# Searching the 32 largest scores over 288 folded columns instead of 576, in an attention kernel with two layers of experts

## The diff under test

For each row the keys are split in two halves a and b of 288. The kernel subtracts keys in SBUF beforehand, so that the matmuls of the columns of a give a-b instead; those of b come first, unchanged. ScalarE takes relu(a-b) and relu(b-a), each over 288 columns of both heads of a pair, and GpSimd forms the smaller one b - relu(b-a), the larger one b + relu(a-b), and a itself, which is the smaller one plus relu(a-b). Every column then has one larger and one smaller score; of the 32 largest scores at most 16 are among the smaller ones. VectorE searches the larger ones to rank 32 (4 `max`, 3 `match_replace`) and the smaller ones to rank 16 (2 and 1), over 288 columns each, and finds the threshold from the two sorted lists by a `min` and a maximum. The mask is no longer a comparison and a product on GpSimd: ScalarE makes relu(threshold - score), scaled by 2^80, GpSimd subtracts it from the exponential, and the relu in ScalarE's copy of the turned rows sets what is below zero to zero. The first pair is folded by VectorE. The lags grow (AV_LAG 6 to 8), the experts beside the attention start at step 42, V is loaded from SyncE's queue, and `keep_dense` has 3 products a step where it had 5.

```diff
+BIG = 2.0 ** 80
...
+    KR = HS % P
+    TOP, LOW_TOP = 32, 16
...
-        top8 = keys[1].take("top8", [P, 8, 4, 8])
+        tops = keys[1].take("tops", [P, 8, TOP + LOW_TOP])
+        thr = keys[1].take("thr", [P, 8])
...
-        work = rings.take("work", [P, 2, S])
         ex = rings.take("ex", [P, 4, S])
+        folds = [rings.take("fold0", [P, 2, 2, HS])]
...
-        att = a_mid.take("att", [P, 3, S])
         attT = a_mid.take("attT", [P, 2, KC, P])
+        folds += [a_mid.take(f"fold{i}", [P, 2, 2, HS]) for i in (1, 2)]
...
-        LAST = P
-        RING, EXR, ATR = 8, 4, 3
-        EXP_LAG, TR_LAG, AV_LAG = 2, 5, 6
+        SUMS = slice(P, P + W)
+        RING, EXR, FOLDS = 8, 4, 3
+        EXP_LAG, SHORT_LAG, TR_LAG, AV_LAG = 5, 6, 7, 8
+        PAIRS = HEADS // 2
+        ON_DVE = HEADS - 2
+        KEY_REST, KEY_FIRST = 2, (0, 1, 3, 4)
+        LESS = {3: 0, 4: 1, SPLIT + 3: SPLIT + 1, SPLIT + 4: SPLIT + 2}
         STEPS = HEADS + AV_LAG
...
+            if t == KEY_REST:
+                return [(b, slice(2 * KR * b, 2 * KR * (b + 1))) for b in range(B)]
+            return [(key_rows(t)[0], slice(0, P))]
+
+        def key_rows(t):
+
+            b, i = (0, KEY_FIRST.index(t)) if t in KEY_FIRST else (1, t - SPLIT - 1)
+            return b, (HS, HS + P, 0, P)[i]
+
+        def key_columns(ap, t):
+
+            if t == KEY_REST:
+                return ap.rearrange("p a (two s) -> p a two s", two=2)[:, :, :, HS - KR:HS]
+            start = key_rows(t)[1]
+            return ap[:, :, start:start + P]
+
+        def key_turned(t, src):
+            turned = four(bank[:, key_bank(t), :])[:, :, src]
+            return turned.rearrange("p a (two s) -> p a two s", two=2) if t == KEY_REST else turned
 
         def pair_half(p):
 
-            return p - p % 2, slice(p % 2 * HS, (p % 2 + 1) * HS)
...
-            return p - p % 2, slice(p % 2 * HS, (p % 2 + 1) * HS)
+            return p - p % 2, slice(HS, S) if p % 2 == 0 else slice(0, HS)
+
+        def fold_of(k):
+            return folds[k % FOLDS]
...
+            def load_key(t):
+                if t != KEY_REST:
+                    b, start = key_rows(t)
+                    sp.dma_start(k_raw[:, t], heads(k, b, start, P)).then_inc(k_loaded[t], 16)
+                    return
+                sp.wait_ge(rest_cleared, 1)
+                for b in range(B):
+                    for i in range(2):
+                        o = (2 * b + i) * KR
+                        sp.dma_start(k_raw[o:o + KR, t], heads(k, b, (i + 1) * HS - KR, KR)).then_inc(k_loaded[t], 16)
+                    o = 2 * b * KR
+                    sp.dma_start(k_rest[o:o + KR], heads(k, b, S - KR, KR)).then_inc(k_loaded[t], 16)
 
             def load_q(t):
...
+            for t in (SPLIT + 3, SPLIT + 4):
+                pool.wait_ge(k_loaded[t], 16)
+                pool.wait_ge(k_loaded[LESS[t]], 16)
+                nc.gpsimd.tensor_tensor(k_raw[:, t], k_raw[:, t], k_raw[:, LESS[t]], ALU.subtract).then_inc(k_less, 1)
...
+            def fold_least(k):
+
+                pool.wait_ge(sc_copied, 2 * k + 2)
+                r = 2 * k % RING
+                nc.gpsimd.tensor_tensor(fold_of(k)[:, :, 1, :], sc[:, r:r + 2, HS:S], fold_of(k)[:, :, 1, :], ALU.subtract).then_inc(folded, 1)
+
+            def fold_other(k):
+                pool.wait_ge(folded, 3 * k + 1)
+                r = 2 * k % RING
+                nc.gpsimd.tensor_tensor(sc[:, r:r + 2, 0:HS], fold_of(k)[:, :, 1, :], fold_of(k)[:, :, 0, :], ALU.add).then_inc(folded, 1)
+
+            def fold_most(k):
+                r = 2 * k % RING
+                pool.wait_ge(folded, 3 * k + 2)
+                nc.gpsimd.tensor_tensor(fold_of(k)[:, :, 0, :], sc[:, r:r + 2, HS:S], fold_of(k)[:, :, 0, :], ALU.add).then_inc(folded, 1)
+
             def mask(g):
-                pool.wait_ge(thr_found, g + 1)
-                if g >= ATR:
-                    pool.wait_ge(attT_made, g - ATR + 1)
-                nc.gpsimd.tensor_scalar(att[:, g % ATR, :], sc[:, g % RING, :], top8[:, g % RING, 3, 7:8], None, ALU.is_ge).then_inc(keep_made, 1)
-                pool.wait_ge(keep_made, g + 1)
                 pool.wait_ge(ex_made, g + 1)
-                nc.gpsimd.tensor_tensor(att[:, g % ATR, :], att[:, g % ATR, :], ex[:, g % EXR, :], ALU.mult).then_inc(att_made, 1)
+                pool.wait_ge(short_made, g + 1)
+                nc.gpsimd.tensor_tensor(ex[:, g % EXR, :], ex[:, g % EXR, :], sc[:, g % RING, :], ALU.subtract).then_inc(masked, 1)
...
-            for g in range(HEADS - 2):
-                if g % H == 0 and g // H + 1 < T:
-                    split_q(g // H + 1)
+            for k in range(1, FOLDS):
+                pool.wait_ge(folded, 3 * k)
+                fold_least(k)
+                fold_other(k)
+                fold_most(k)
+                if k == 1:
+                    split_q(1)
+            for g in range(ON_DVE):
+                k = g // 2 + FOLDS
+                if g % H == H // 2 and (g + H // 2) // H + 1 < T:
+                    split_q((g + H // 2) // H + 1)
                 mask(g)
+                if k < PAIRS:
+                    if g % 2 == 0:
+                        fold_least(k)
+                        fold_other(k)
+                    else:
+                        fold_most(k)
...
             def copy_scores(p):
+
                 g, cols = pair_half(p)
+                k, made, scale = g // 2, bank[:, score_bank(p):score_bank(p) + 2, 0:HS], BIG * float(D) ** -0.5
                 act.wait_ge(sc_made, p + 1)
-                if p == g and g >= RING:
-                    act.wait_ge(att_made, g + 1 - RING + 1)
-                nc.scalar.activation(sc[:, g % RING:g % RING + 2, cols], bank[:, score_bank(p):score_bank(p) + 2, 0:HS],
-                                     ACT.Copy, scale=float(D) ** -0.5).then_inc(sc_copied, 1)
+                if p == g:
+                    if g >= RING:
+                        act.wait_ge(masked, g + 1 - RING + 1)
+                    nc.scalar.activation(sc[:, g % RING:g % RING + 2, cols], made, ACT.Copy, scale=scale).then_inc(sc_copied, 1)
+                    return
+                if k >= FOLDS:
+                    act.wait_ge(thr_found, k - FOLDS + 1)
+                nc.scalar.activation(fold_of(k)[:, :, 1, :], made, ACT.Relu, scale=-scale)
+                nc.scalar.activation(fold_of(k)[:, :, 0, :], made, ACT.Relu, scale=scale).then_inc(sc_copied, 1)
 
             def exponent(g):
-                act.wait_ge(max_found, g + 1)
+                act.wait_ge(folded, 3 * (g // 2) + 3)
+                act.wait_ge(neg_made, g // 2 + 1)
                 if g >= EXR:
-                    act.wait_ge(att_made, g - EXR + 1)
-                nc.scalar.activation(negmax[:, g % RING:g % RING + 1], top8[:, g % RING, 0, 0:1], ACT.Copy, scale=-1.0).then_inc(neg_made, 1)
-                act.wait_ge(neg_made, g + 1)
-                nc.scalar.activation(ex[:, g % EXR, :], sc[:, g % RING, :], ACT.Exp, bias=negmax[:, g % RING:g % RING + 1]).then_inc(ex_made, 1)
+                    act.wait_ge(attT_made, g - EXR + 1)
+                nc.scalar.activation(ex[:, g % EXR, :], sc[:, g % RING, :], ACT.Exp, bias=negmax[:, g % RING:g % RING + 1], scale=1 / BIG).then_inc(ex_made, 1)
+
+            def fall_short(g):
+
+                act.wait_ge(thr_found, g // 2 + 1)
+                act.wait_ge(ex_made, g + 1)
+                nc.scalar.activation(sc[:, g % RING, :], sc[:, g % RING, :], ACT.Relu, bias=thr[:, g % RING:g % RING + 1], scale=-1.0).then_inc(short_made, 1)
 
             def copy_attT(g):
                 act.wait_ge(attT_made, g + 1)
                 if g >= 2:
                     act.wait_ge(av_made, g - 1)
                 whole, sums = head_banks(g)
-                nc.scalar.activation(attT[:, g % 2, 0:KC - 1, :].rearrange("p c q -> p (c q)"), bank[:, whole, :], ACT.Copy)
-                nc.scalar.activation(attT[:, g % 2, KC - 1, :], bank[:, sums, LAST:LAST + P], ACT.Copy).then_inc(attT_copied, 1)
+                turned = bank[:, whole:sums + 1, :].rearrange("p b w -> p (b w)")[:, 0:KC * P]
+                nc.scalar.activation(attT[:, g % 2].rearrange("p c q -> p (c q)"), turned, ACT.Relu).then_inc(attT_copied, 1)
...
+            def subtract_keys(t):
+                dve.wait_ge(k_loaded[t], 32 * 3 if t == KEY_REST else 16)
+                if t == KEY_REST:
+                    nc.vector.tensor_tensor(k_raw[:, t], k_raw[:, t], k_rest[:, :, :], ALU.subtract).then_inc(k_diff, 1)
+                    return
+                dve.wait_ge(k_loaded[LESS[t]], 16)
+                nc.vector.tensor_tensor(k_raw[:, t], k_raw[:, t], k_raw[:, LESS[t]], ALU.subtract).then_inc(k_diff, 1)
+
+            def fold_first():
+
+                dve.wait_ge(sc_copied, 2)
+                least, most, b_half = fold_of(0)[:, :, 1, :], fold_of(0)[:, :, 0, :], sc[:, 0:2, HS:S]
```

(146 more changed lines are left out.)

59 lines of the change are left out of this document (26 added, 33 removed).

## What the kernel has to compute

```python
def _attn_ref(q, k, v):                       # q, k, v: (2, 8, 576, 64) float32
    scores = 1.0 / np.sqrt(D) * np.matmul(q, k.transpose(0, 1, 3, 2))
    kth = np.partition(scores, -32, axis=-1)[..., -32:-31]
    scores = np.where(scores >= kth, scores, -1000000000.0)
    scores = scores - np.max(scores, axis=-1, keepdims=True)
    attn = np.exp(scores)
    attn = attn / (np.sum(attn, axis=-1, keepdims=True) + 1e-09)
    return np.matmul(attn, v).astype(np.float32)

def reference(...):
    attn_out = _attn_ref(q, k, v)
    x = attn_out.transpose(0, 2, 1, 3).reshape(1152, 512)
    x = _moe_ref(x, ...)    # argmax over 8 experts per token, 512 -> 1024 -> 512 with relu
    return _moe2_ref(x, ...)  # 4 experts, every token through all of them, weighted sum
```

## Baseline

| | before |
|---|---|
| time, median of 3 (lowest, highest) | 897.88 us (897.32, 898.22) |
| the profiled execution's own span | 893.6 us |
| VectorE busy, slices 2 to 17 of 40 | 9 tenths or more in each |
| VectorE, whole span | 545.6 us (61%) |
| TensorE, whole span | 854.3 us (96%) |
| ScalarE / GpSimd, whole span | 341.9 us (38%) / 301.5 us (34%) |
| first `max` starts, last `max` of the last pair ends | 15.27 us, 376.93 us |
| one ScalarE pass over 128x576 (copy of scores, L820) | 645 ns |
| chain that ended last | TensorE 54%, VectorE 40% |

### Its profile

The page is one execution under the profiler, slowest core; times in us unless marked ns, Lnnn a source line. Parts: engine busy times, 40 slices in busy tenths (PEclk is TensorE's granted clock), DMA queues, the critical chain, the costliest instruction groups (busy, mean ns, idle before and its releaser), DMA issues.

```text
span 893.6 us, 13581 instructions
## 1 busy us (share of the span) xinstructions
PE 854.3 (96%) x4884; PEld 714.9 (80%) x4884; DVE 545.6 (61%) x1083; ACT 341.9 (38%) x726; POOL 301.5 (34%) x253
## 2 busy tenths in 40 slices
PE   7799999967999999989999999999999999999998
PEld 6588888855676766657777999899898999899886
DVE  5999999999999999963562542342141422332111
ACT  5455656544765656533654322222030311122010
POOL 7976767657676869512111300000000000000000
PEclk9599999996999999999999999999999999999999
DMA  9320000032354554137390700211011200000001
GB/s 205 104 95 13 25 13 13 14 133 88 123 207 135 213 159 143 65 121 268 135 321 34 271 1 1 95 39 57 0 48 48 94 0 0 0 0 0 35 23 47
DMA packets 49394, 75.60 MB, mean 85 GB/s; under 512 B 24624, under 2 KB 24624, under 8 KB 49328
## 3 DMA queue, kind: packets, MB, share of 16 engines
q1 hardware_dynamic: 43088, 60.62, 20.0%
q0 software_dynamic: 4160, 13.63, 5.0%
q10 hardware_dynamic: 2080, 0.52, 0.3%
HBM read 63.49 MB, written 11.27 MB: 84 GB/s over the span
## 4 chain that ended last, share of the span: by engine, by line
PE 54%; DVE 40%; issue 3%; ACT 2%; DMA 1%; ACTq 0%; SPq 0%; DVEq 0%
DVE work L1141 18%; PE bank L1558 17%; PE bank L1560 17%; PE bank L1559 17%; DVE top L1146 14%; DVE top L1132 5%; PE bank L1553 2%; ACT w2h L922 1%; ACT w1h L922 1%; DMA k_raw<-in_k_dram 1%; PE bank L1619 0%; DVE kTl L1093 0%; DVE w2l L1383 0%; DVE den L1159 0%; DVE x_cur L1174 0%
## 5 line engine op out<-in xcount | busy, mean ns | idle before, releaser
L1146 DVE MAX8 top<-work 128x8 f32<-128x576 f32 x216 | 152.3, 743 | 0.0
L681 POOL TENSOR_SCALAR att<-sc,top 128x576 f32<-128x576 f32 x70 | 120.8, 1726 | 81.2 <-DVE top L1146 80.5
L1495 DVE SCALAR_TENSOR_TENSOR hT<-bank,hT 128x384 fp32r<-128x384 f32 x96 | 52.7, 557 | 126.1 <-ACT hT L1044 125.7
L1558 PE MATMUL bank<-xT,w1h 128*128 128x384 f32 x384 | 128.8, 335 | 0.6 <-issue 0.6
L1560 PE MATMUL bank<-xT,w1h 128*128 128x384 f32 x384 | 128.4, 334 | 0.0
L1559 PE MATMUL bank<-xT,w1l 128*128 128x384 f32 x384 | 128.3, 334 | 0.0
L1044 ACT ACTIVATE hT<-bank 128x384 fp32r<-128x384 f32 x96 | 46.9, 492 | 194.5 <-PE bank L1560 194.5
L1560 PE MATMUL bank<-w2l,hT 128*128 128x512 f32 x288 | 112.2, 390 | 0.0
L1559 PE MATMUL bank<-w2h,hT 128*128 128x512 f32 x288 | 112.2, 390 | 0.0
L1558 PE MATMUL bank<-w2h,hT 128*128 128x512 f32 x288 | 112.1, 389 | 0.0
L1141 DVE MATCH_REPLACE8 work<-top,work 128x576 f32<-128x576 f32 x144 | 106.4, 744 | 0.0
(11 more groups left out here) (278 smaller groups left out, 1447.5 us busy)
## 6 DMA issues: line engine op xcount, KB each, us to landing
w_raw<-in_moe_w_dram SPq DMA_DIRECT2D x92, 512.0 KB, 6.1
q_raw<-in_q_dram SPq DMA_DIRECT2D x18, 128.0 KB, 3.2
v_one<-in_v_dram POOLq DMA_DIRECT2D x18, 128.0 KB, 5.1
out_dram<-x_tok SPq DMA_DIRECT2D x9, 256.0 KB, 2.0
y_dram<-zero POOLq DMA_DIRECT2D x2, 1024.0 KB, 6.7
w_early<-in_moe_w_dram SPq DMA_DIRECT2D x4, 512.0 KB, 7.9
y_dram<-b_ys POOLq DMA_DIRECT2D x7, 256.0 KB, 5.3
k_raw<-in_k_dram SPq DMA_DIRECT2D x6, 256.0 KB, 5.1
```

What stands on the lines that cost most here:

```text
L681: nc.gpsimd.tensor_scalar(att[:, g % ATR, :], sc[:, g % RING, :], top8[:, g % RING, 3, 7:8], None, ALU.is_ge).then_inc(keep_made, 1)
L1146: nxt = nc.vector.max(out=top8[:, g % RING, i + 1, :], in_=work[:, j, :])
L1495: nc.vector.scalar_tensor_tensor(out=hTl(b)[:, f, :], in0=bank[:, HB + f % 4, 0:BW], scalar=0.0, in1=f32(hTh(b)[:, f, :]), op0=ALU.max, op ...
L1558: nc.tensor.matmul(dst, high_lhs, high_rhs, start=start, stop=False)
```

## A guess before measuring

VectorE was taken to bound the kernel until 377 us, with other engines close. Pairs save 27 and 12 us, the start costs 6 and imperfect overlap 3: net 30 us less, likeliest 868 us, 8 in 10 between 849 and 889.

## Measured

Change in run time: +6.0%.

| | before | changed |
|---|---|---|
| median | 897.76 us | 950.91 us |
| lowest, highest | 897.32, 898.22 | 949.96, 951.52 |
| ratio (95% interval) | | 1.0599 (1.0581 to 1.0617) |
| span of the profiled execution | 893.6 us | 949.3 us |

The account below looks back on a forecast made before the run.

Parts of the forecast that it names:

- the pairs were to save 39 us: Searches: 21 pairs save 1.3 us each (27 us), 15 pairs beside the experts 0.8 us each (12 us).
- VectorE bounds the kernel before, with 10.05 us a pair: Until 377 us VectorE searches without a gap: `max` and `match_replace` make 9.7 of a pair's 10.05 us.
- The shorter searches take 0.36 and 0.43 us, 7.8 us a pair: VectorE's twelve `max` and eight `match_replace` over half the columns take about 0.36 and 0.43 us, 7.8 a pair.
- The small operations add 0.5 us: On VectorE the negative maximum, the `min` and the last maximum add 0.5 us to a pair.
- VectorE's pace of 8.65 us a pair holds up to step 42: Up to step 42, with two filling products a step fewer on TensorE, VectorE's 8.65 us sets the pair.
- the waits between four nearly full engines hold it at 9.2 us after that: Beside the experts, TensorE's order and waits between four full engines hold a pair at about 9.2 us.
- strongest way to the other side: Folding waits behind GpSimd's masks, masks behind ScalarE: a pair costs 10.2 us, the kernel 908 us; slower had chance 0.10.
- The start costs 6 us: Before the first search, key differences, the relus and three folding passes cost some 6 us more.
- After the last search the work is the same: Behind the last search the forecast expected the same work as before.
- Too much work on GpSimd: Follow-up rival: GpSimd's five passes a pair are the limit; cutting two folds gives 870 to 900 us; no chance given.
- A slower TensorE clock or too little filling: Follow-up rival: TensorE's lower clock sets the step; 5 filling products restore 0.97 and give under 935 us; no chance given.

Follow-up runs that it names:

- 890.3 us version: Masks-first kernel with queries loaded ahead of V (899.8 us), its min made a reduction and negative maximum moved to ScalarE: 890.3 us, ratio 0.9933.

## Afterwards

### Why the prediction was wrong

It said 868 us, 30 us faster; the time was 950.9 us, 53 us slower. **The main cause is a ring of waits that the change closed between ScalarE, GpSimd and TensorE.** The mask of a head now needs a relu of ScalarE that stood last in ScalarE's step, behind a copy that waits for TensorE's transposes of the head before, which wait for that head's mask. One turn takes 4.61 us of the changed kernel's trace, and no two of its 70 masks on GpSimd start less than 4.60 us apart. Other work of ScalarE and GpSimd, and later the experts' work on TensorE, lengthen the turn, so that a pair took 10.99 us. Moving the relu forward in ScalarE's list, with no work added or taken, brought 950.9 us down to 921.8, and masks then often followed one another after 2.94 to 2.99 us. What was left was a second ring: ScalarE's copy of scores waited for a mask that stood behind GpSimd's folding passes, and these for ScalarE. Letting GpSimd do both masks of a pair ahead of its three folding passes, with the relu first of all in a step, brought it to 902.6 us. That is 48 of the 53 us, by order alone.

In the forecast's terms: the pairs were to save 39 us and cost 34, and that is 73 of the 86 us by which its sum and the profiled executions differ. Work behind the last search, put at nothing, came to 14.4 us.

Point by point:

- *VectorE bounds the kernel before, with 10.05 us a pair.* Right as far as it went, but how near the next limit stood was underrated. With all searches of the kernel before run over half their columns it took 884.9 us instead of 896.5: TensorE, busy 98 us from 200 to 300 us, stood right behind, filled with products that nobody reads. With 3 such products a step instead of 5 it took 861.2 us (the kernel before with 3 products alone: 895.7). So a halving that costs nothing to prepare is worth 35 us, and the forecast wanted 30 after paying for the folding.
- *The shorter searches take 0.36 and 0.43 us, 7.8 us a pair.* Right: four `max` in a row took 1.52 us, and a `match_replace` with its load 0.43.
- *The small operations add 0.5 us.* Their sizes were right only with GpSimd idle (163 to 174 ns for the `min`, 141 to 154 for the negative maximum). From 100 to 400 us of the changed kernel they took 532 and 327 ns on average, as they waited for GpSimd's passes, and with both masks first 853 and 323. In the changed kernel this cost nothing: with both replaced a pair still took 10.99 us. With the rings open and the second tile of queries loaded ahead of V, replacing them brought 899.8 us down to 890.3.
- *VectorE's pace of 8.65 us a pair holds up to step 42, and the waits between four nearly full engines hold it at 9.2 us after that.* This is the step that failed: the first 21 pairs took 10.48 us each and the last 15 took 11.71. The engines' work was added up well (GpSimd's pass was 1.41 us as put), but whether four engines fit into 9 us is not a matter of their sums: it depends on who waits for whom and where in each list. The order of one turn stands in the diff, and the turn as measured, 4.61 us a head, makes 9.2 us a pair, above the 8.65 before any other work. The sum also entered VectorE's saving as 1.3 us a pair where 10.05 less 8.65 is 1.4, which makes 2 us. The forecast had named the thing as its strongest way to the other side, "a pair costs the round of all of them, 10.2 us", with 908 us and a chance of 10%. So the mechanism was seen and its price was not: the round was 0.8 us a pair longer than that, and it should have been the main case.
- *The start costs 6 us.* 7.3 us until the first search.
- *After the last search the work is the same.* This put at nothing what became 14.4 us. The masks trail the searches by more, 10.7 us where it was 1.9, and there they follow one another at the ring's turn of 5.65 us. The rest took 5.6 us longer. Part of this is TensorE's granted clock, 0.76 on average over the 20 us from 428 us (a mixture of 1.2 and 2.4 GHz) where it had been 0.91 in the 20 us from 378 us; before it, TensorE had waited for masks. The same six matmuls with expert weights just before the next experts took 4.65 us instead of 2.82. How much of the 5.6 us this makes was not tested by a run of its own. It isn't peculiar to the closed ring: with both rings open the rest took 518.6 us and in the 890.3 us version 523.1, where the kernel before had 514.8.

Two rivals fell, one of them in part. Too much work on GpSimd: with two of three folding passes cut to 8 columns the attention ended 15 us earlier, where 90 would have been due, and the masks still came no closer than 4.60 us. A slower TensorE clock or too little filling: with 5 products for 3 the granted clock from 100 to 200 us was 1.00 instead of 0.94, GpSimd and VectorE did no more in that stretch, and the kernel took 954.1 us. From 200 to 300 us the clock stayed at 0.86 in both and came back to 0.98 when both rings were open; how much of the loss there went by way of the clock wasn't separated.

Even with the rings and these waits gone, at 890.3 us, the kernel stays 22 us above the forecast: a pair took 9.48 us on average where the sum had 8.96, and what follows the last search took 10 us more than before.

### What to carry to other kernels

When a change gives an operation of one engine's step to another, write down the ring before adding up busy times: follow one unit from engine to engine until the same engine's next unit, with the place of every operation in its list, and compare the sum with the step that is hoped for. Put the operation that others wait for first in its engine's step. And before halving what bounds a kernel, look at what is second, here 5% behind and partly filled with work that does nothing.

### What the runs showed of the hardware that was not expected

A VectorE operation on 32 elements a row took up to 4.5 us in the run with only the relu moved (shortest 165 ns) while GpSimd's passes ran one behind the other, and 853 ns on average with both masks of a pair first. In the changed kernel the 20 of its 36 that started with GpSimd idle took 163 to 174 ns, and the other 16 took 931 ns on average. Only some kinds were hit: `tensor_tensor` with two inputs in SBUF and `tensor_scalar` (323 ns on average, shortest 140), but not `max` (440 ns on average, longest 463) nor `tensor_reduce` (166 ns). The same minima as a `tensor_reduce` took 200 to 227 ns in the changed kernel with that edit. The Trainium skill, SBUF — State Buffer, section "Who interferes with whom", says that a VectorE instruction with two SBUF inputs contends with a GpSimd instruction that reads SBUF, and one with a single input outside the two-port modes does not; the runs agree, with these numbers, for `tensor_tensor`, `max` and `tensor_reduce`. Whether `tensor_scalar`, which has one input and was hit all the same, ran in a two-port mode no run here shows. A wait can outlast one GpSimd instruction: one of 3.86 us ended only with the third pass in a row. GpSimd's own passes kept their 1.41 us on average.
